# Attention lead without TensorE fillers, with first gates in one pass and weight splits moved behind the split of x

## What was changed

The filler matmuls and their helper go. The first gates of units 0 and 1 are one Sigmoid pass in place of Tanh and an affine copy, with that function's table loaded first and the Silu table after them. On VectorE unit 0's second scan comes ahead of gating k. ScalarE computes the activation ahead of the weight split in steps before NATIVE. VectorE's deferred weight split moves from before a step's hidden tile to behind the middle gap and the split of h, and is also deferred where x is turned in a middle gap. Two turns of x move by one gap.

```diff
--- before.py
+++ after.py
@@ -230,7 +230,7 @@
             return x.rearrange("p (r m) -> p r m", r=2)
 
 
-        places = {2: (10, 15, 19), 3: (21, 24, 27), 4: (31, 34, 38), 5: (42, 45, 49), 6: (52, 54, 56), 7: (58, 60, 63)}
+        places = {2: (10, 15, 19), 3: (21, 24, 28), 4: (31, 34, 38), 5: (42, 45, 49), 6: (52, 54, 57), 7: (58, 60, 63)}
         for u in range(2 * B, UNITS):
             first = 3 * last_step(u // B - 2) + 2 + 8 * (u % B)
             places[u] = (first, first + 2, first + 5)
@@ -247,7 +247,7 @@
 
         def gives_way(n):
 
-            return any(at == 5 for u, at in windows(3 * n + 3))
+            return any(at == 5 for gap in (3 * n + 3, 3 * n + 4) for u, at in windows(gap))
 
         def w1_slots(j, part, of=wts):
             return of[:, 3 * j:3 * j + 3, part, :]
@@ -380,10 +380,6 @@
 
         @block.tensor
         def _(pe):
-            def keep_clock(n):
-                for _ in range(n):
-                    nc.tensor.matmul(banks[GATE][:, 0:P], ones[:], ones[:], start=True, stop=True)
-
             def scores(u):
 
 
@@ -539,16 +535,12 @@
                     mm.then_inc(out_full, 1)
 
             pe.wait_ge(ones_set, 1)
-            keep_clock(16)
             pe.wait_ge(ident_loaded, 16)
             turn_k(0)
-            keep_clock(5)
             scores(0)
             new_state(0)
-            keep_clock(6)
             outputs(0)
             turn_k(1)
-            keep_clock(1)
             scores(1)
             turn_x(0)
             new_state(1)
@@ -622,17 +614,24 @@
         def _(act):
             def gate_rev(u):
 
+
                 f = cols(u, REV, FWD - REV)
                 act.wait_ge(rev_loaded[u % IN], 16 * (u // IN + 1))
+                if u < LEAD:
+                    nc.scalar.activation(f, f, ACT.Sigmoid).then_inc(rev_gated, 1)
+                    return
                 nc.scalar.activation(f, f, ACT.Tanh, scale=0.5).then_inc(rev_tanh, 1)
-                act.wait_ge(rev_tanh, u + 1)
+                act.wait_ge(rev_tanh, u - LEAD + 1)
                 nc.scalar.activation(f, f, ACT.Copy, scale=0.5, bias=0.5).then_inc(rev_gated, 1)
 
             def gate_fwd(u):
                 f = cols(u, FWD, KEY - FWD)
                 act.wait_ge(fwd_loaded[u % IN], 16 * (u // IN + 1))
+                if u < LEAD:
+                    nc.scalar.activation(f, f, ACT.Sigmoid).then_inc(fwd_gated, 1)
+                    return
                 nc.scalar.activation(f, f, ACT.Tanh, scale=0.5).then_inc(fwd_tanh, 1)
-                act.wait_ge(fwd_tanh, u + 1)
+                act.wait_ge(fwd_tanh, u - LEAD + 1)
                 nc.scalar.activation(f, f, ACT.Copy, scale=0.5, bias=0.5).then_inc(fwd_gated, 1)
 
             def copy_kgn(u):
@@ -715,20 +714,21 @@
 
             act.dma_start(ident[:], ident_d).then_inc(ident_loaded, 16)
             act.dma_start(causal[:], causal_d).then_inc(causal_loaded, 16)
-            nc.scalar.preload_act_table_set("silu_and_others")
+            nc.scalar.preload_act_table_set("sigmoid_and_others")
             gate_rev(0)
             gate_fwd(0)
             act.dma_start(gains[:], grows).then_inc(gains_loaded, 16)
             gate_rev(1)
             copy_kgn(0)
             gate_fwd(1)
+            nc.scalar.preload_act_table_set("silu_and_others")
             squares(0)
             copy_kgn(1)
             gate_rev(2)
             copy_x(0)
             for n in range(N1):
                 c, tokens, j = step(n)
-                if split_in(n) is not None:
+                if n >= NATIVE and split_in(n) is not None:
                     split_w1(split_in(n))
                 if split_late_in(n) is not None:
                     split_w1(split_late_in(n))
@@ -737,6 +737,8 @@
                     act.wait_ge(hid_made, n - 1)
                 nc.scalar.activation(act_out[:, n % 2, 0:tokens.size], banks[GATE][:, 0:tokens.size],
                                      ACT.Silu).then_inc(act_made, 1)
+                if n < NATIVE and split_in(n) is not None:
+                    split_w1(split_in(n))
                 attention(3 * n)
                 attention(3 * n + 1)
                 if n >= NATIVE:
@@ -925,8 +927,8 @@
             dve.wait_ge(consts_set, 4)
             decay_to_end(0)
             inverse(0)
+            decay_over_end(0)
             gate_k(0)
-            decay_over_end(0)
             gate_q(0)
             decay_to_end(1)
             dve.wait_ge(causal_loaded, 16)
@@ -944,8 +946,6 @@
             for n in range(N1):
                 c, tokens, j = step(n)
                 attention(3 * n)
-                if n > 0 and split_in(n - 1) is not None and gives_way(n - 1):
-                    split_w1(split_in(n - 1))
                 dve.wait_ge(act_made, n + 1)
                 dve.wait_ge(val_up, n + 1)
                 nc.vector.tensor_tensor(hraw[n % HS][:, LO, 0:tokens.size], banks[VAL][:, 0:tokens.size],
@@ -953,6 +953,8 @@
                 attention(3 * n + 1)
                 if n >= NATIVE:
                     split_h(n, tokens.size)
+                if n > 0 and split_in(n - 1) is not None and gives_way(n - 1):
+                    split_w1(split_in(n - 1))
                 attention(3 * n + 2)
                 if split_in(n) is not None and not gives_way(n):
                     split_w1(split_in(n))
```

## The program it belongs to

```python
f = sigmoid(f_logit)
for t in range(S):
    state = f[:, :, t, :, None] * state + einsum('bhd,bhe->bhde', k[:, :, t], v[:, :, t])
    y[:, :, t] = einsum('bhd,bhde->bhe', q[:, :, t], state)
x = y as (3072, 384)
xn = x / sqrt(mean(x * x) + 1e-6) * rms_g
g = xn @ w_gate                       # 384 x 1536
x2 = (silu(g) * (xn @ w_val)) @ w_out # 1536 x 384
r = maximum(x2 @ w_in, 0)             # 384 x 2048
out = (r * r) @ w_out2                # 2048 x 384
```

## Where the time went without the edit

| | us |
|---|---|
| median of 3 runs (lowest to highest) | 935.62 (935.08 to 936.38) |
| profiled execution | 934.78 |
| its span | 930.6 |
| TensorE matmul busy | 922.8 (99%) |
| VectorE busy | 504.8 (54%) |
| ScalarE busy | 347.2 (37%) |
| GpSimd busy | 143.5 (15%) |

### Its profile

The page is one execution under the profiler, slowest core; times in us unless marked ns, Lnnn a source line. Parts: engine busy times, 40 slices in busy tenths (PEclk is TensorE's granted clock), DMA queues, the critical chain, the costliest instruction groups (busy, mean ns, idle before and its releaser), DMA issues.

```text
span 930.6 us, 16705 instructions
## 1 busy us (share of the span) xinstructions
PE 922.8 (99%) x6994; PEld 767.4 (82%) x6994; DVE 504.8 (54%) x991; ACT 347.2 (37%) x623; POOL 143.5 (15%) x152
## 2 busy tenths in 40 slices
PE   8999999999999999999999999999999999999998
PEld 7998788888888888888888888888888888888887
DVE  7887777868785777677222254334343343343332
ACT  5765343324333333332233343342332332332332
POOL 1147111111220211111014431001010010010000
PEclk9999999999999999999999999999999999999999
DMA  9932321112230311200033320000100100200001
GB/s 334 342 110 73 105 93 60 59 60 93 72 105 16 137 60 60 92 1 2 1 119 102 94 92 1 35 35 1 68 1 1 69 1 0 68 1 1 35 0 37
DMA packets 27809, 61.29 MB, mean 66 GB/s; under 512 B 2641, under 2 KB 11601, under 8 KB 27729
## 3 DMA queue, kind: packets, MB, share of 16 engines
q1 hardware_dynamic: 27296, 59.88, 19.1%
q10 hardware_dynamic: 432, 0.30, 0.1%
HBM read 50.72 MB, written 9.44 MB: 65 GB/s over the span
## 4 chain that ended last, share of the span: by engine, by line
PE 95%; DVE 2%; issue 2%; DMA 1%; SPq 0%; POOL 0%; ACT 0%; POOLq 0%; DVEq 0%
PE bank L485 31%; PE bank L610 21%; PE bank L524 20%; PE bank L505 16%; PE bank L429 1%; PE bank L400 1%; PE bank L454 1%; PE bank L434 1%; PE bank L461 1%; DMA vn<-in_vt 1%; PE bank L537 0%; DVE wts L881 0%; DVE hp_raw L951 0%; DVE xs L864 0%; DVE fqk L776 0%
## 5 line engine op out<-in xcount | busy, mean ns | idle before, releaser
L485 PE MATMUL bank<-xp,wts 128*128 128x512 f32 (+1 forms) x1368 | 310.4, 378 | 0.1
L485 PEld LDWEIGHTS bank<-xp,wts 128*128 128x128 f32 x1368 | 241.7, 188 | 45.7 <-issue 0.3
L610 PE MATMUL bank<-xp,wts 128*128 128x512 f32 x864 | 211.4, 389 | 0.0
L524 PE MATMUL bank<-hp,wts 128*128 128x512 f32 x846 | 207.0, 389 | 0.0
L610 PEld LDWEIGHTS bank<-xp,wts 128*128 128x128 f32 x864 | 162.2, 188 | 33.7
L524 PEld LDWEIGHTS bank<-hp,wts 128*128 128x128 f32 x846 | 158.8, 188 | 33.0
L681 ACT CAST hp<-hp_raw 128x512 fp32r<-128x512 f32 (+1 forms) x172 | 104.3, 606 | 208.4 <-DVE hp_raw L951 120.2
L972 DVE TENSOR_TENSOR hp_raw<-act_out 128x512 f32<-128x512 f32 x96 | 80.8, 842 | 178.7 <-ACT act_out L757 178.7
L887 DVE TENSOR_TENSOR hp<-hp_raw,hp 128x512 fp32r<-128x512 f32 (+1 forms) x172 | 119.2, 693 | 93.3 <-ACT hp L681 93.1
L505 PE MATMUL bank<-hp,wts 128*128 128x512 f32 (+1 forms) x684 | 159.9, 378 | 0.0
L505 PEld LDWEIGHTS bank<-hp,wts 128*128 128x128 f32 x684 | 120.8, 188 | 22.8
(11 more groups left out here) (68 smaller groups left out, 563.6 us busy)
## 6 DMA issues: line engine op xcount, KB each, us to landing
fqk<-in_qkf SPq DMA_DIRECT2D x24, 512.0 KB, 4.9
vn<-in_vt SPq DMA_DIRECT2D x24, 288.0 KB, 5.2
wts_raw<-in_w SPq DMA_DIRECT2D x12, 576.0 KB, 11.3
fqk<-in_qkf SPq DMA_DIRECT2D x24, 260.0 KB, 4.1
fqk<-in_qkf SPq DMA_DIRECT2D x24, 256.0 KB, 3.3
wts_raw<-in_w SPq DMA_DIRECT2D x16, 384.0 KB, 3.5
x2d<-x2s SPq DMA_DIRECT2D x6, 768.0 KB, 4.7
xp_raw<-x2d SPq DMA_DIRECT2D x6, 768.0 KB, 4.4
```

Of the source, the lines that this page charges most:

```text
L485: mm = nc.tensor.matmul(banks[bank][:, 0:tokens.size], wts[:, slot, wpart, bass.ts(t, P)], xp[c % 2][:, xpart, t, tokens], start=(i == 0), ...
L524: mm = nc.tensor.matmul(banks[ACC2[t]][:], wts[:, 2 * j + 1, wpart, bass.ts(t, P)], hp[(N1 + m) % HS][:, hpart, :], start=(j == 0 and i == 0),
L610: mm = nc.tensor.matmul(banks[UP2[m % 4]][:], wts[:, 2 * j, wpart, bass.ts(t, P)], xp[g % 2][:, xpart, t, :], start=(i == 0), stop=(i == 3 ...
```

## On the chip

Change in run time: +0.43%.

The changed kernel takes 939.76 us (939.05 to 940.32, 4 runs) against 935.62 us before: 4.1 us more, ratio 1.0043 with a 95% interval of 1.0031 to 1.0055.

What follows compares the result with a forecast made beforehand. TensorE matmuls were taken to bound the kernel (99% busy), so only the first 50 us could move. Lead +1.4, gates -0.2, ScalarE -0.6 and deferred split +0.9 gave +1.5 us, 937.1 us; predicted 937.0 us, range 934.0 to 939.2.

Steps and rivals of the forecast that it cites:

- The slow lead: Lead before the first product: without fillers, state product, outputs and x turn run 1.6 times as long, about +1.4 us.
- slow first products would not matter: First products after the lead: some are slow as well without fillers, but VectorE is the fuller engine there; nothing added.
- The gates: Lead: one pass saves about 0.63 us per gate, second scan not behind k; v lands at 10.5 us regardless; -0.2 us kept.
- ScalarE's new order: Early steps: TensorE's 0.62 us wait for an activation behind ScalarE's splits goes, -0.6 us.
- The deferred split: Gate product of 37.71 us: weight split ends near 39.7 us instead of 37.66; of 2.0 us, +0.9 us left.

## Afterwards

### Why the prediction of 937.0 us was wrong

The main cause of the 4.1 us is two losses that add: TensorE runs the lead (units 0 and 1, ahead of the loop) slow without its fillers, and the deferred weight splits hold up the gate products of steps 7 and 10. With the fillers put back alone the kernel took 937.44 us, with the split order put back alone (the weight split ahead of the hidden tile, and not deferred for a turn of x in a middle gap) 938.16 us, with both put back 935.52 us, against 935.44 us of the kernel before on the same chip. The prediction saw both losses and undersized both, and it booked gains that did not come. Slower was the right side of its sum of +1.5 us, but the time lies 0.56 us above its range of 934.0 to 939.2 us.

**The slow lead, forecast at +1.4 us: right mechanism, too small.** The prediction counted unit 0's state product and outputs and a turn of x, 1.6 times as long. Between the traces of the kernel before and of the changed one these pieces grew by 0.43, 0.78 (1.18 to 1.96 us) and 0.35 us, 1.56 us together. It left out unit 1's state product, which stands on TensorE between the x turn and the first product: 0.68 us became 1.02, and the first product starts when it is through. Part of this growth is hidden behind VectorE's masks: from the start of unit 0's state product to the first product it was 8.51 us instead of 6.78, 1.73 us more. The prediction also held that slow first products would not matter. In the changed kernel's trace they were fast already; in the kernel before with only its fillers removed the first twelve pieces took 2.93 us instead of 1.60, and the way from the first product to step 7 was 1.47 us longer. So in three pairs of traces the fillers' absence moves the first product by 1.4 to 2.0 us, and in the medians it costs 2.3 to 2.8 us (939.76 against 937.44, 938.16 against 935.52, 938.23 against 935.44). That slow first products fill the difference is shown in one trace only. The Trainium skill, "TensorE: Matmul & The Clock Gate", Part 1, says that the array runs at 1.2 GHz when it has been idle and at 2.4 GHz once it has been busy, and that how many matmuls run slow differs between runs of one kernel. The durations agree in direction, by a factor between 1.5 and 1.8 and not by the full 2: 7 matmuls of 128 columns in the microsecond from 3.00 us and 11 in that from 5.00 us under the old fillers, 0.90 us for an x turn that takes 0.55 us at the fast rate, 2.93 us for twelve product pieces that take 1.60 us.

**The gates, forecast at -0.2 us: nothing kept.** The one-pass gates did start unit 0's first scan 0.72 us earlier (4.72 against 5.44 us). Its state product still could not start before v: 11.32 us against 10.55 us before, and these 0.77 us are the rest of the 2.50 us by which the first product came later. V itself landed later in four of the five traces with the new gates that kept the load of the gains in its place, by 0.3 to 0.8 us, and with fillers and split order put back the first product was at 17.99 us, 0.66 us later than before. A second part of the term was misread: with the second scan ahead of k, k is ready later (its turn starts at 8.24 us instead of 7.61 us), and where the five fillers follow that turn they keep the scores to about 10.0 us instead of 9.54 us. With the load of the gains moved behind unit 1's first gates the first product came at 17.65 us, but v was also early once without that edit, so the cause of its later landing is open.

**ScalarE's new order, forecast at -0.6 us: off the path.** TensorE's wait of 0.62 us for an activation did go, and with fillers and split order put back step 6 came 0.87 us earlier after the first product (15.90 against 16.77 us). At step 7 all of it was gone (20.39 against 20.38 us): that product waited 0.66 us for VectorE's split, which had kept its distance from the first product (18.99 against 18.98 us). The step that failed is the one from "a wait of TensorE is removed" to "time is removed". The kernel before had shown it: there this split ends at 37.66 us and step 7's product starts at 37.71 us, and from 34.28 us on the chain of waits runs through GpSimd and VectorE up to that split, not through TensorE.

```profile
34.28 1.29 POOL fqk L982
35.58 0.62 POOL ends L990
36.20 0.02 issue
36.22 0.17 DVE dmin L819
36.39 0.17 DVE wts L881
```

**The deferred split, forecast at +0.9 us of a possible 2.0: two deferrals cost 1.8 us in the traces.** In the medians it is 1.6 us without fillers (939.76 against 938.16) and 1.9 us with them (937.44 against 935.52). In the changed kernel the chain of waits lists what now stands between the same point and step 7's product:

```profile
38.76 0.03 DVE dmin L821
38.79 0.05 issue
38.84 0.42 DVE hp_raw L951
39.26 0.46 DVE xp L871
39.73 0.01 issue
39.74 0.42 DVE hp L889
40.16 1.28 DVE wts L883
41.44 0.04 issue
41.48 1.34 PE bank L481 x9
```

The hidden tile, x and h, 0.42 + 0.46 + 0.42 = 1.3 us, went ahead of a split that was the last thing awaited. The prediction named these pieces, took 2.0 us for them where they are 1.3 us, and then left only 0.9 us because VectorE's total work stays the same. Nothing of the 1.3 us came back: step 7 was 1.27 us later after the first product. The trace shows why the work behind could not move up: unit 3's scores stand on TensorE behind the late product, so VectorE's masks waited 0.82 us for them. With the fillers in place, not deferring this split took the ratio to the kernel before from 1.0021 (937.44 us) to 1.0008 (935.95 us), which is 1.2 us. A second deferral, that of step 8's split, was not in the sum at all: before, this split was put off only past the first gap of step 9, and now it comes behind the hidden tile and the split of h as well. The way from step 7 to step 10 is 13.47 us before, 13.60 us with the moved turns and no split deferred, and 14.15 us with this deferral, which is 0.55 us for it.

**Later turns of x: a gain not counted.** From step 10 to the last matmuls the changed kernel needs 0.44 us less (871.66 against 872.10 us). Before, TensorE waited 0.58 us for unit 6's x at 94.17 us; one gap later the turn waits for nothing. The sum had this at nothing. Unit 3's moved turn shows no gain: its wait of 0.29 us goes, but where no split is deferred step 10's product then waits 0.8 us for the split of x, and the way from step 7 to it is 0.13 us longer than before.

The sum by the two traces: +2.50 (first product) + 1.27 (to step 7) + 0.68 (to step 10) - 0.44 = +4.01 us at the last matmuls; the medians differ by 4.14 us.

### What to carry to other kernels

Before booking a removed wait as a gain, follow the next wait on the same engine: if it ends with another engine whose chain lacks the removed piece, the gain is returned there. A piece deferred on the engine that feeds the full one can cost the whole length of what is put ahead of it (1.27 us of 1.3 us here), even if that engine's total work is unchanged, when its later work waits for the full engine's output. A TensorE that idles at the start paid here with every piece up to the first long run of products, so filler matmuls in otherwise idle time are to be taken out only with the durations of those pieces in view.

### What the runs showed of the hardware

The granted clock of the profile does not show the slow start: PEclk reads 1.00 in every window read up to 24 us, in the kernel before, in the changed one and in the kernel before without fillers, while the same four turns took 0.63, 1.09 and 1.09 us. Behind the last matmul it does fall, to 0.50 in the window from 935.00 to 936.50 us of the changed kernel. The moment from which TensorE is fast differs from trace to trace: without fillers the first twelve product pieces took 1.60 us from 19.39 and from 19.83 us in two kernels and 2.93 us from 19.35 us in a third. The times of one kernel spread by 2.7 us with only the split order put back (936.83 to 939.50 us) and by 1.2 us with the fillers as well (934.67 to 935.85 us), but also by 2.3 us with only the fillers put back (936.65 to 938.98 us), so that the spread comes from the start alone is not shown.

The second table load was harmless, as it fell where its engine waits anyhow: on ScalarE of the changed kernel it stands at 10.51 us, took 1.28 us and ended 4.1 us before ScalarE's next work. The Trainium skill, "ScalarE: Activation LUTs", *What ACT_TABLE_LOAD costs*, gives about 1283 ns for the load itself, and the trace agrees.

The span and the time do not move alike: the profiled span grew by 6.3 us (930.6 to 936.9) and that execution's time by 4.27 us, while the last 18 matmuls moved by 4.01 us. The rest of the span's growth, 2.3 us, lies behind the start of those matmuls. It goes with the fillers: this end of the span is 7.3 us long in the five traces with fillers and 9.6 to 9.8 us in the three without, on the same matmuls and stores, and the time does not grow with it. Why is open; a kernel is to be judged by its time or by its last matmul, and not by its span.
